# Twelve row one-hots of a router, divided among three engines in place of two

## The chip, the cores and the metric

One core of a Trainium2 chip runs the whole program. The metric is device time in microseconds for one execution; the kernel before takes 376.99 us, the median of three runs (376.7 to 377.21).

## The reference

A linear attention with a decaying state, and behind it two mixtures of experts, each with a router that sends every row to one expert. 1536 rows (2 batches of 768), 384 columns, 8 experts with 1024 hidden units; the second mixture gives each expert room for 384 rows.

```python
for t in range(S):                              # attention
    cur = einsum('bhd,bhe->bhde', u[None] * k_t, v_t)
    y[:, :, t] = einsum('bhd,bhde->bhe', r_t, state + cur)
    state = w * state + einsum('bhd,bhe->bhde', k_t, v_t)
...
e_idx = argmax(logits, axis=1)                  # each mixture
gate_w = softmax(logits)[arange(N), e_idx]
h = maximum(x[e_idx == e] @ w1[e], 0)
out[e_idx == e] = gate_w * (h @ w2[e])
```

## The kernel before

The program has five stretches: attention (to about 63 us of the profiled span), the route of layer 0, its expert tiles (about 77 to 228), the route of layer 1, its expert tiles. Each engine has its own program written out in order; semaphores join them, and nothing is reordered by a scheduler.

An expert tile is 128 rows of one expert. GpSimd gathers the rows (xg) by an indirect DMA, TensorE turns them (p_xt), ScalarE copies them to xT, TensorE multiplies by w1 (p_h, L1263), ScalarE and VectorE split the result into a high and a low part, TensorE multiplies by w2 (p_o, L1285), ScalarE scales by the gate (y_row), GpSimd scatters the rows. SyncE loads each expert's weights. In each layer the second expert's are not issued before the first gather has landed (L475).

The route turns logits into a plan. The 1536 rows lie as 12 chunks of 128 rows, one per partition. VectorE works out each row's place (pos_i, L962) and its row within its tile (row_i, then row_f, L964, which raises rows_known), the one-hot of the tile (til_oh) and that times the row's number (til_id, L969, raises place_ready). For each chunk c a one-hot of the row within the tile is made, row_oh[:, c, :], 128x128 in f16: a row of 0 to 127 (iota_b) is compared with row_f[:, c] (row_onehot, L368). VectorE makes chunks 0 to 8 (L970, row_oh_ready), GpSimd chunks 9 to 11 (onehots, L650, row_oh_pool). TensorE adds up twelve matmuls of row_oh and til_id in ids_ps (p_sl in the rows, place_ids, L1198); the sum holds, for every place of every tile, the row that goes there. VectorE makes src_idx from it (L976, raises sources_known), by which GpSimd gathers the first two tiles, then the rest of the plan up to last_tile (L993, raises plan_known), for which TensorE waits. TensorE's keep_clock matmuls (L1094, p_o<-ones_b) compute nothing that is used; they stand in its waiting times, 34 behind place_ids and 18 behind plan_known. The same one-hots serve once more for the gates (place_gates, L1210), in the first tile of each layer.

ScalarE in the route (exponentials, L764) copies the ends of the experts' tiles, takes the exponential of the shifted logits, and then waits for the plan.

Of the kernel before, what the change touches and what calls it, by code (L numbers as in the profile page):

```python
# [23 lines left out]
F16 = mybir.dt.float16  # L24
I32 = mybir.dt.int32
ALU = mybir.AluOpType
ACT = mybir.ActivationFunctionType
AX = mybir.AxisListType
P = 128
# [26 lines left out]

def chain_program(nc, rkv, kr_t, w_and_u, small, e1w1, e1w2, wg2, e2w1, e2w2, wg2_e, out):
    B, S, _, H, D = rkv.shape
    E, DM, F = e1w1.shape
    N = B * S  # L60
    T = P
    NT = N // T
# [15 lines left out]
    GATES = 3  # L78
    GSTEP = 2048.0
    NT_POOL = NT // 4  # L80
    NT_DVE = NT - NT_POOL
    WARM_SETUP, WARM_GROW, WARM_MASK, WARM_LAST, WARM_RANK, WARM_PLACE, WARM_PLAN, WARM_FIRST = 26, 8, 16, 48, 36, 34, 18, 4
    WARM_Y, WARM_LOGITS = 8, 14
    FAR = 4096.0
# [11 lines left out]
    with ctx:  # L96
        sb = lambda name, shape, dt=F32: ctx.enter_context(nc.sbuf_tensor(name, shape, dt))
        sem = lambda name: ctx.enter_context(nc.semaphore(name))
# [8 lines left out]
        iota_p = sb("iota_p", [P, P])  # L107
# [4 lines left out]
        ones_e = sb("ones_e", [P, E])  # L112
# [30 lines left out]
        with ExitStack() as of_attention:  # L143
            sa = lambda name, shape, dt=F32: of_attention.enter_context(nc.sbuf_tensor(name, shape, dt))
# [52 lines left out]
        row_f = sb("row_f", [P, NT])  # L197
        til_f = sb("til_f", [P, NT])
        row_oh = sb("row_oh", [P, NT, P], F16)
        til_oh = sb("til_oh", [P, NT, NX])  # L200
        til_id = sb("til_id", [P, NT, NX], F16)
        til_v = sb("til_v", [P, NT, GATES, NX], F16)
# [116 lines left out]
        rows_known = sem("rows_known")  # L319
        row_oh_ready = sem("row_oh_ready")  # L320
        row_oh_pool = sem("row_oh_pool")
        over_cap = sem("over_cap")
        probed = sem("probed")
        sources_known = sem("sources_known")
# [43 lines left out]
        def row_onehot(eng, c):  # L368
            return eng.tensor_scalar(row_oh[:, c, :], iota_b[:, :], row_f[:, c:c + 1], None, ALU.is_equal)
# [153 lines left out]
        def _(pool):  # L523
# [125 lines left out]

            def onehots(layer):  # L650
                pool.wait_ge(rows_known, layer + 1)
                for c in range(NT_DVE, NT):
                    row_onehot(gp, c).then_inc(row_oh_pool, 1)


            gp.indirect_dma_start(out=probe[:, :], out_offset=None, in_=wg2[:, :],
                                  in_offset=bass.IndirectOffsetOnAxis(ap=part_i[:, :], axis=0)).then_inc(probed, 16)
            onehots(0)
            pool.wait_ge(probed, 16)
            for q in range(XRING):  # L660
# [7 lines left out]
            for par in range(2):  # L668

                pool.wait_ge(x_gathered[par][0], 16 * ((last + 4 - par) >> 1))  # L670
            mark(layer_mark, layer_marked)
            onehots(1)
            pool.wait_ge(sources_known, 2)
            for par in range(AHEAD):
# [8 lines left out]
        def _(act):  # L683
            sa = nc.scalar
# [79 lines left out]
            def exponentials(layer):  # L764
                if layer == 1:

                    act.wait_ge(ranked, 2)
                    sa.activation(rk2[:, :, :], rank_ps, ACT.Relu, scale=FAR, bias=cap_far[:, :]).then_inc(over_cap, 1)
                act.wait_ge(ends_known, layer + 1)
                copy(plan_ends[layer][0:1, :], ends[0:1, 1:E + 1]).then_inc(ends_sent, 1)  # L770
                act.wait_ge(shifted, layer + 1)
                sa.activation(ex[:, :, :], dif[:, :, :], ACT.Exp).then_inc(exp_done, 1)

            def turn_x(layer, j):

                act.wait_ge(x_turned[layer], j + 1)
                copy(xT[:, :, :], p_xt[:, 0:DM].rearrange("p (c t) -> p c t", t=T)).then_inc(xT_ready[layer], 1)
# [5 lines left out]
            def tile(layer, j, par, what):  # L783
# [10 lines left out]
                if first:  # L794
# [4 lines left out]
                    .then_inc(y_scaled[layer], 1)  # L799

            exponentials(0)
            last = all_tiles(act, 0, tile, lambda: turn_x(0, 0))
            router_yT(last)
            exponentials(1)
            all_tiles(act, 1, tile, lambda: turn_x(1, 0))

        @block.vector
        def _(dve):
# [117 lines left out]
            def route(layer, lg):  # L926
# [42 lines left out]
                tt(til_id[:, :, :], til_oh[:, :, :], over_e(ids[:, :], NX), ALU.mult).then_inc(place_ready, 1)  # L969
                for c in range(NT_DVE):  # L970
                    row_onehot(nv, c).then_inc(row_oh_ready, 1)
# [115 lines left out]
        def _(pe):  # L1087
# [110 lines left out]
            def place_ids(layer):  # L1198

                pe.wait_ge(place_ready, layer + 1)  # L1200
                turns = [*range(NT_DVE - 1), *range(NT_DVE, NT), NT_DVE - 1]
                for n, c in enumerate(turns):
                    if c < NT_DVE:
                        pe.wait_ge(row_oh_ready, layer * NT_DVE + c + 1)
                    else:
                        pe.wait_ge(row_oh_pool, layer * NT_POOL + c - NT_DVE + 1)
                    last = mm(ids_ps, row_oh[:, c, :], til_id[:, c, :], start=(n == 0), stop=(n == NT - 1))  # L1207
                last.then_inc(placed, 1)

# [8 lines left out]
            def route(layer):  # L1218

                pe.wait_ge(onehot_ready, layer + 1)  # L1220
                for c in range(NT):
                    last = mm(tot_ps, ones_b[:, :], oh[:, c, :], start=(c == 0), stop=(c == NT - 1))
                last.then_inc(counted, 1)
                mm(rank_ps, before_b[:, :], oh[:, :, :], start=True, stop=False)
                for c in range(NT - 1):
                    last = mm(rank_ps[:, c + 1:NT, :], ones_b[:, :],
                              oh[:, c:c + 1, :].broadcast_to([P, NT - 1 - c, E]), start=False, stop=(c == NT - 2))
                last.then_inc(ranked, 1)
                keep_clock(p_o, WARM_RANK)
                place_ids(layer)  # L1230
                keep_clock(p_o, WARM_PLACE)
                pe.wait_ge(plan_known, layer + 1)
                keep_clock(p_o, WARM_PLAN)
# [127 lines left out]
```

## Time and profile before

| | us |
|---|---|
| median of three runs | 376.99 |
| the profiled execution | 375.66 |
| its span | 373.72 |
| TensorE busy in the span | 349.8 (94%) |
| VectorE busy | 206.2 (55%) |
| ScalarE busy | 136.9 (37%) |
| GpSimd busy | 164.8 (44%) |

The profile is of one execution. In its rows PE is TensorE's matmuls, PEld its weight loads, DVE is VectorE, ACT ScalarE, POOL GpSimd, SP SyncE; SPq and POOLq are the instruction queues of the last two. Times are microseconds from the start of the span unless they are marked ns. Names stand without buffer numbers, so w_sb is w1_sb0 or w1_sb1, and rk, id and others have lost their digits. A line can be that of a helper: L685 is ScalarE's copy, L369 the one-hot, L1094 keep_clock. An instruction whose idle time before it was ended by another has that one's name in brackets.

### The profile page before, as it was taken

Reading aid. Unit: us, or ns where it says so; the run is one execution under the profiler, and the core shown is the slowest. Engines: PE = TensorE matmul, PEld = TensorE weight load, DVE = VectorE, ACT = ScalarE, POOL = GpSimd, SP = SyncE. Lnnn points to the kernel's source line nnn. Section 1 sums busy time; section 2 is a strip of 40 time slices with the busy share of each in tenths; the row PEclk is TensorE's granted clock in tenths of the full one; section 3 lists DMA queues with packets and bytes.
Section 4 is the critical chain, followed back from the end, with each engine's and each line's share of the span. In section 5 each row is a group of like instructions: output and inputs, shape, how many; then the busy total and the mean of one; then the engine's idle time right before and its main releaser. Section 6 shows DMA issues by size and latency. Waiting matters only on the chain.

```text
span 373.7 us, 10323 instructions
## 1 busy us (share of the span) xinstructions
PE 349.8 (94%) x3278; PEld 340.3 (91%) x3279; DVE 206.2 (55%) x537; ACT 136.9 (37%) x285; POOL 164.8 (44%) x294
## 2 busy tenths in 40 slices
PE   6789999899999999999999997899999999999990
PEld 5679989789999999999999996799999999999990
DVE  5877776878885545555555593835015554155110
ACT  4567776124552122212222341034215555155210
POOL 4999981435563333332222262426224544344311
PEclk9999999899999999999999999899999999999997
DMA  7989775689994111001102401197199995681100
GB/s 246 415 341 310 284 267 200 194 282 391 390 396 146 43 43 43 30 34 43 43 26 72 177 26 34 35 336 249 44 310 350 317 350 174 258 317 37 31 23 18
DMA packets 31472, 68.41 MB, mean 183 GB/s; under 512 B 5525, under 2 KB 21188, under 8 KB 31312
## 3 DMA queue, kind: packets, MB, share of 16 engines
q1 hardware_dynamic: 27696, 57.76, 43.4%
q0 software_dynamic: 3744, 10.23, 8.4%
q8 instruction: 19, 0.31, 0.3%
q14 instruction: 13, 0.11, 0.1%
HBM read 59.15 MB, written 10.14 MB: 185 GB/s over the span
## 4 chain that ended last, share of the span: by engine, by line
PE 83%; DMA 6%; DVE 3%; POOL 3%; issue 1%; ACT 1%; SPq 1%; POOLq 0%; ACTq 0%; DVEq 0%
PE p_h L1263 37%; PE p_o L1285 29%; DMA w_sb<-in_moe_w 3%; PE p_x L1133 3%; PE p_y L1159 3%; PE p_sc L1174 3%; PE p_xt L1240 2%; DMA nat<-in_rkv 2%; PE p_y L1144 1%; PE p_o L1094 1%; PE p_kv L1123 1%; DMA xg<-x_rows,src_idx 1%; POOL prod L554 1%; POOL prod L552 1%; PE p_sl L1207 1%
## 5 line engine op out<-in xcount | busy, mean ns | idle before, releaser
L1263 PE MATMUL p_h<-xT,w_sb 128*128 128x128 f32 x1296 | 149.3, 275 | 1.5 <-ACT xT L685 1.0
L1263 PEld LDWEIGHTS p_h<-xT,w_sb 128*128 128x128 f32 x1296 | 148.3, 192 | 2.2 <-issue 1.3
L1026 DVE SCALAR_TENSOR_TENSOR h_lo<-p_h,h_hi 128x512 fp32r<-128x512 f32 x54 | 37.4, 692 | 79.1 <-ACT h_hi L788 78.0
L1043 DVE CUSTOM_DVE_ANT_0 lg_prod<-y_row,wg_all 128x384 f32<-128x384 f32 x112 | 55.7, 553 | 41.7 <-ACT y_row L798 41.6
L1285 PE MATMUL p_o<-w_hi,h_hi 128*128 x216 | 75.2, 348 | 0.0
L788 ACT ACTIVATE h_hi<-p_h 128x512 fp32r<-128x512 f32 x54 | 32.3, 598 | 112.1 <-PE p_h L1263 112.1
L1285 PE MATMUL p_o<-w_hi,h_lo 128*128 x216 | 73.0, 338 | 0.0
L1285 PE MATMUL p_o<-w_lo,h_hi 128*128 x216 | 73.0, 338 | 0.0
L595 POOL TENSOR_TENSOR dst_mark<-zeros 128x1 f32<-128x1 f32 x54 | 14.8, 273 | 106.2 <-DVE y_row L1043 67.9
L874 DVE TENSOR_TENSOR w_lo<-w_raw,w_hi 128x1024 fp32r<-128x1024 f32 x36 | 42.0, 1221 | 7.5 <-ACT w_hi L685 7.5
L595 POOL TENSOR_TENSOR src_mark<-zeros 128x1 f32<-128x1 f32 x54 | 19.7, 365 | 48.3 <-PE p_xt L1240 33.0
L798 ACT ACTIVATE y_row<-p_o,gate_slot 128x384 f32<-128x384 f32 x27 | 15.7, 582 | 68.4 <-PE p_o L1285 68.4
L1285 PEld LDWEIGHTS p_o<-w_lo,h_hi 128*128 128x128 f32 x216 | 40.7, 188 | 0.0
L1285 PEld LDWEIGHTS p_o<-w_hi,h_hi 128*128 128x128 f32 x216 | 40.6, 188 | 0.0
L1285 PEld LDWEIGHTS p_o<-w_hi,h_lo 128*128 128x128 f32 x216 | 40.6, 188 | 0.0
L685 ACT ACTIVATE w_hi<-w_raw 128x1024 fp32r<-128x1024 f32 x36 | 35.5, 1055 | 0.6 <-issue 0.6
L610 POOL DMA_INDIRECT xg<-x_rows,src_now x27 | 28.8, 1065 | 5.9 <-issue 4.1
L865 DVE COPY_PREDICATED sc<-causal,p_sc 128x1024 f32<-128x1024 int32 x12 | 16.3, 1357 | 8.9 <-PE p_sc L1174 8.8
L685 ACT ACTIVATE xT<-p_xt 128x384 f32<-128x384 f32 x29 | 14.0, 484 | 18.8 <-PE p_xt L1240 18.5
L1094 PE MATMUL p_o<-ones_b 128*128 128x128 bf16 x254 | 18.6, 239 | 0.9 <-DVE last_tile L993 0.9
L622 POOL DMA_INDIRECT x_rows<-y_row,dst_now x15 | 15.2, 1013 | 8.4 <-issue 8.4
L1094 PEld LDWEIGHTS p_o<-ones_b 128*128 128x128 bf16 x254 | 17.4, 109 | 1.1 <-DVE last_tile L993 1.1
(183 smaller groups left out, 360.1 us busy)
## 6 DMA issues: line engine op xcount, KB each, us to landing
w_sb<-in_moe_w SPq DMA_DIRECT2D x12, 1536.0 KB, 10.6
w_raw<-in_moe_w SPq DMA_DIRECT2D x12, 1536.0 KB, 10.7
nat<-in_rkv SPq DMA_DIRECT2D x11, 576.0 KB, 8.0
krT<-in_kr_by_dim SPq DMA_DIRECT2D x12, 512.0 KB, 7.0
x_rows<-x_rows SPq DMA_DIRECT2D x12, 192.0 KB, 3.0
out<-zeros SPq DMA_DIRECT2D x1, 2304.0 KB, 16.3
wg_all<-in_moe_w_gate_by_expert SPq DMA_DIRECT2D x1, 1536.0 KB, 8.0
xg<-x_rows,src_now POOLq DMA_INDIRECT x27, 4.0
```

What stands on the lines that cost most here:

```text
L595: gp.tensor_tensor(of[:, :], zeros[:, 0:1], zeros[:, 0:1], ALU.add).then_inc(signal, 1)
L610: gp.indirect_dma_start(out=xg[par][:, 0:width], out_offset=None, in_=src[:, :], in_offset=bass.IndirectOffsetOnAxis(ap=rows, axis=0))\
L685: copy = lambda o, i: sa.activation(o, i, ACT.Copy)
L788: sa.activation(h_hi[:, n * FH:(n + 1) * FH, :], p_h[n][:, :, :], ACT.Relu).then_inc(h_high[layer], 1)
L798: sa.activation(y_row[par][:, 0:DM], p_o[:, 0:DM], ACT.Copy, scale=gate_slot[layer][:, bass.ds(j, 1)])\
L865: nv.copy_predicated(sc[n % B][:, :, :, :], low, p_sc[:, :, :, :]).then_inc(masked, 1)
L874: tt(w2_lo[:, at:at + PCW], w2_raw[place][:, n * PCW:(n + 1) * PCW], w2_hi[:, at:at + PCW].bitcast(F32), ALU.subtract).then_inc(w2_ready, 1)
L1026: stt(h_lo[:, at, :], p_h[n][:, :, :], 0.0, h_hi[:, at, :].bitcast(F32), ALU.max, ALU.subtract).then_inc(h_ready[layer], 1)
L1043: last = nv.tensor_tensor_reduce(out=lg_prod[:, n, :], in0=y_row[par][:, 0:DM], in1=wg2_all[:, e, :], op0=ALU.mult, op1=ALU.add, scale=1.0 ...
L1094: mm(at[:, 0:P], ones_b[:, :], ones_b[:, :], start=(n == 0), stop=(n == count - 1))
L1263: last = mm(p_h[half][:, f, :], w1_sb[place][:, c, col:col + P], xT[:, c, :], start=(c == 0), stop=(c == DC - 1))
L1285: last = mm(p_o[:, 0:DM], lhs[:, f, :], rhs[:, here], start=(f == 0 and m == 0), stop=(f == FC - 1 and m == 2))
```

## The change

ScalarE takes four chunks, VectorE keeps five (0 to 4), GpSimd its three (9 to 11). [...] For chunks 5 to 8 it takes the square of (row_f[:, c] minus 0 to 127) into a new tile row_far, which is 0 where the one-hot is to be 1 and at least 1 elsewhere, and then, for the four at once, relu(1 - row_far). It waits for all four squares in between, and raises row_oh_act once. TensorE takes the chunks in another order and waits for the new semaphore.

```diff
-    NT_DVE = NT - NT_POOL
+    NT_ACT = NT // 3
+    NT_DVE = NT - NT_POOL - NT_ACT
...
                 sa.activation(ex[:, :, :], dif[:, :, :], ACT.Exp).then_inc(exp_done, 1)
+                act.wait_ge(rows_known, layer + 1)
+                for n in range(NT_ACT):
+                    c = NT_DVE + n
+                    sa.activation(row_far[:, n, :], iota_p[:, :], ACT.Square, scale=-1.0, bias=row_f[:, c:c + 1])\
+                        .then_inc(row_far_ready, 1)
+                act.wait_ge(row_far_ready, NT_ACT * (layer + 1))
+                sa.activation(row_oh[:, NT_DVE:NT_DVE + NT_ACT, :], row_far[:, :, :], ACT.Relu, scale=-1.0,
+                              bias=ones_e[:, 0:1]).then_inc(row_oh_act, 1)
...
-                turns = [*range(NT_DVE - 1), *range(NT_DVE, NT), NT_DVE - 1]
+                first_act, first_pool = NT_DVE, NT_DVE + NT_ACT
+                turns = [*range(NT_DVE - 2), *range(first_pool, NT), *range(first_act, first_pool), NT_DVE - 2, NT_DVE - 1]
...
+                    elif c < first_pool:
+                        pe.wait_ge(row_oh_act, layer + 1)
```

The rest of the diff declares row_far (128 x 4 x 128, f16) and the two semaphores, and keeps GpSimd's chunk numbers as they were.

TensorE in the route of layer 0, before: the last keep_clock ahead of place_ids, the twelve matmuls, and what follows (p_sl is ids_ps; in brackets the semaphores that an instruction waits for).

```order
143 L1094 MATMUL p_o<-ones_b 128x128 x36
144 L1207 MATMUL p_sl<-til_id,row_oh 128x22 [waits row_oh_ready,place_ready]
145 L1207 MATMUL p_sl<-til_id,row_oh 128x22 [waits row_oh_ready] x7
146 L1207 MATMUL p_sl<-til_id,row_oh 128x22 [waits row_oh_pool] x3
147 L1207 MATMUL p_sl<-til_id,row_oh 128x22 [waits row_oh_ready]
148 L1094 MATMUL p_o<-ones_b 128x128 x34
149 L1094 MATMUL p_o<-ones_b 128x128 [waits plan_known]
```

TensorE at the same place in the changed kernel.

```order
143 L1106 MATMUL p_o<-ones_b 128x128 x36
144 L1222 MATMUL p_sl<-til_id,row_oh 128x22 [waits row_oh_ready,place_ready]
145 L1222 MATMUL p_sl<-til_id,row_oh 128x22 [waits row_oh_ready] x2
146 L1222 MATMUL p_sl<-til_id,row_oh 128x22 [waits row_oh_pool] x3
147 L1222 MATMUL p_sl<-til_id,row_oh 128x22 [waits row_oh_act] x4
148 L1222 MATMUL p_sl<-til_id,row_oh 128x22 [waits row_oh_ready] x2
149 L1106 MATMUL p_o<-ones_b 128x128 x34
150 L1106 MATMUL p_o<-ones_b 128x128 [waits plan_known]
```

VectorE's matmuls ahead of GpSimd's have gone from eight to three, ScalarE's four stand behind GpSimd's, and VectorE's last two at the end.

ScalarE in the route of layer 0, before: from the last weight split ahead of it to its first copy of the turned rows.

```order
91 L685 ACTIVATE w_hi<-w_raw 128x1024 x2
92 L685 ACTIVATE plan_ends<-ends 1x8 [waits ends_known]
93 L772 ACTIVATE ex<-dif 128x96 [waits shifted]
94 L379 TENSOR_LOAD code [waits plan_known]
95 L379 ISA x2
96 L390 TENSOR_LOAD last_tile
97 L390 ISA x2
98 L685 ACTIVATE xT<-p_xt 128x384 [waits x_turned_l0]
```

ScalarE at the same place in the changed kernel.

```order
91 L689 ACTIVATE w_hi<-w_raw 128x1024 x2
92 L689 ACTIVATE plan_ends<-ends 1x8 [waits ends_known]
93 L776 ACTIVATE ex<-dif 128x96 [waits shifted]
94 L780 ACTIVATE row_far<-iota_p,row_f 128x128 [waits rows_known]
95 L780 ACTIVATE row_far<-iota_p,row_f 128x128 x3
96 L783 ACTIVATE row_oh<-row_far,ones_e 128x512 [waits row_far_ready]
97 L383 TENSOR_LOAD code [waits plan_known]
98 L383 ISA x2
99 L394 TENSOR_LOAD last_tile
100 L394 ISA x2
101 L689 ACTIVATE xT<-p_xt 128x384 [waits x_turned_l0]
```

Five instructions stand between the exponential and the wait for the plan. ScalarE's order has one ACT_TABLE_LOAD in either kernel, at its start. Both layers have the same rows at these places, but that TensorE keeps the route of layer 1 behind the tiles.

## Rows read from the trace of the kernel before

**Rows 1.** The page, chain that ended last: shares of the span by engine.

```profile
PE 83%; DMA 6%; DVE 3%; POOL 3%; issue 1%; ACT 1%; SPq 1%; POOLq 0%; ACTq 0%; DVEq 0%
```

**Rows 2.** The chain that ended last, route of layer 0: start us, us, what.

```profile
69.31 0.36 DVE row_oh L369
...
71.31 0.19 DVE src_idx L976
...
71.52 0.04 POOLq L662
...
72.30 3.52 DMA xg<-x_rows,src_idx
...
76.53 11.74 DMA w_sb<-in_moe_w
```

**Rows 3.** The chain that ended last, route of layer 1.

```profile
241.67 1.18 PE p_o L1094 x18
...
243.09 0.56 PE p_xt L1240 x3
```

**Rows 4.** Timeline, layer 0: start, us, engine, line, op, out<-in, count [idle before].

```profile
67.77 0.17 DVE L964 CAST row_f<-row_i 128x12 f32<-128x12 int32 x1
...
68.05 1.79 POOL L369 TENSOR_SCALAR row_oh<-iota_b,row_f 128x128 f16<-128x128 bf16 x3 [9.63 <-DVE row_f L964]
...
70.06 0.57 DVE L369 TENSOR_SCALAR row_oh<-iota_b,row_f 128x128 f16<-128x128 bf16 x3
...
70.72 0.24 DVE L369 TENSOR_SCALAR row_oh<-iota_b,row_f 128x128 f16<-128x128 bf16 x1
...
70.85 0.26 PEld L1207 LDWEIGHTS p_sl<-til_id,row_oh 128*128 128x128 f16 x5
...
76.44 0.49 ACT L685 ACTIVATE xT<-p_xt 128x384 f32<-128x384 f32 x1 [9.37 <-PE p_xt L1240]
...
88.31 3.95 PE L1263 MATMUL p_h<-xT,w_sb 128*128 128x128 f32 x33 [0.56 <-DMA w_sb<-in_moe_w]
```

**Rows 5.** Timeline, route of layer 1.

```profile
235.58 0.17 DVE L964 CAST row_f<-row_i 128x12 f32<-128x12 int32 x1
...
235.85 1.80 POOL L369 TENSOR_SCALAR row_oh<-iota_b,row_f 128x128 f16<-128x128 bf16 x3 [1.48 <-DVE row_f L964]
...
237.03 1.58 DVE L369 TENSOR_SCALAR row_oh<-iota_b,row_f 128x128 f16<-128x128 bf16 x9
...
237.72 0.57 DVE L369 TENSOR_SCALAR row_oh<-iota_b,row_f 128x128 f16<-128x128 bf16 x3
...
238.96 0.18 DVE L976 TENSOR_SCALAR src_idx<-p_sl 128x22 int32<-128x22 f32 x1 [0.27 <-PE p_sl L1207]
...
239.42 1.07 POOL L610 DMA_INDIRECT xg<-x_rows,src_idx  x1 [1.76 <-DVE src_idx L976]
```

**Rows 6.** ScalarE's groups by shape: count | busy us, mean ns | idle before.

```profile
L685 ACT ACTIVATE w_hi<-w_raw 128x1024 fp32r<-128x1024 f32 x36 | 35.5, 1055 | 0.6 <-issue 0.6
...
L798 ACT ACTIVATE y_row<-p_o,gate_slot 128x384 f32<-128x384 f32 x27 | 15.7, 582 | 68.4 <-PE p_o L1285 68.4
L740 ACT ACTIVATE sc<-ident,bonus 128x128 f32<-128x128 f32 x48 | 15.4, 390 | 7.5 <-DVE bonus L851 7.5
L685 ACT ACTIVATE xT<-p_xt 128x384 f32<-128x384 f32 x29 | 14.0, 484 | 18.8 <-PE p_xt L1240 18.5
...
L685 ACT ACT_TABLE_LOAD x1 | 1.3, 1283 | 0.7 <-PEq L1351 0.7
L685 ACT ACTIVATE pk_ps<-pk 128x512 f32<-128x512 f32 x1 | 0.6, 602 | 0.0
```

**Rows 7.** ScalarE's timeline in attention: the four diagonals of one step.

```profile
9.38 1.28 ACT L740 ACTIVATE sc<-ident,bonus 128x128 f32<-128x128 f32 x4
```

**Rows 8.** Windows, layer 0: stretch, length, PE, PEld, DVE, ACT, POOL busy, clock, DMA, GB/s.

```profile
72.00:73.00 1.00, 1.00 (x14) 1.00 (x12) 0.89 (x5) 0.00 (x0) 0.70 (x1) 0.54 0.10 22
...
75.00:76.00 1.00, 0.88 (x9) 0.70 (x8) 0.90 (x4) 0.00 (x0) 0.00 (x0) 0.75 0.40 121
```

More of the change, by code:

```diff
@@ L199, in chain_program @@
         row_oh = sb("row_oh", [P, NT, P], F16)
+        row_far = sb("row_far", [P, NT_ACT, P], F16)
         til_oh = sb("til_oh", [P, NT, NX])
@@ L321, in chain_program @@
         row_oh_pool = sem("row_oh_pool")
+        row_far_ready = sem("row_far_ready")
+        row_oh_act = sem("row_oh_act")
         over_cap = sem("over_cap")
@@ L651, in onehots @@
                 pool.wait_ge(rows_known, layer + 1)
-                for c in range(NT_DVE, NT):
+                for c in range(NT - NT_POOL, NT):
                     row_onehot(gp, c).then_inc(row_oh_pool, 1)
@@ L1204, in place_ids @@
                         pe.wait_ge(row_oh_ready, layer * NT_DVE + c + 1)
+                    elif c < first_pool:
+                        pe.wait_ge(row_oh_act, layer + 1)
                     else:
-                        pe.wait_ge(row_oh_pool, layer * NT_POOL + c - NT_DVE + 1)
+                        pe.wait_ge(row_oh_pool, layer * NT_POOL + c - first_pool + 1)
                     last = mm(ids_ps, row_oh[:, c, :], til_id[:, c, :], start=(n == 0), stop=(n == NT - 1))
```

## The prediction

> **What bounds the kernel now.** I read the chain that ended last first. TensorE's work makes up 83% of it [rows 1], nearly all of it the two expert loops and attention. The change touches neither; it touches the two short stretches, one ahead of each expert loop, in which the router decides which row goes where. The pieces of the chain there (layer 0 in [rows 2], layer 1 in [rows 3]) show that the row one-hots stand on it in both. In layer 0 it goes from the one-hots (row_oh) through the twelve small matmuls into p_sl and src_idx at 71.31 to the first gather, whose rows are there at 75.82 (72.30 + 3.52); that lets SyncE issue the second expert's weights, and these hold the second tile until 88.31 [rows 2, 4]. In layer 1 it goes on through the rest of the plan, which follows src_idx on VectorE, to the warm-up matmuls at 241.67 and the first turn of x at 243.09 [rows 3]. After both the chain is TensorE's dense work, so what the routing gives up should come off the end.
>
> Next the timeline of the two stretches [rows 4, 5]. VectorE makes its nine one-hots in a row. In layer 0 the ninth starts at 70.72 and ends at 70.96; a look into the stretch shows three that start at 70.06 and take 0.57 together, so one starts every 0.165 us (0.57 less 0.24, over two), and the one at 70.06, four steps before the ninth, is the fifth: it ends at 70.30. In layer 1 the nine end at 238.61 (237.03 + 1.58), and the fifth starts at 237.72 and ends at 237.96. From the ninth's end to the start of src_idx, which needs all twelve matmuls, it is 0.35 in both layers (70.96 to 71.31, 238.61 to 238.96). GpSimd's three are long done: 69.84 (68.05 + 1.79) and 237.65 (235.85 + 1.80). So VectorE's one-hots end last, and the matmul that waits for the ninth sets src_idx.
>
> **What is taken away.** VectorE makes five one-hots in place of nine. Its last ends 0.66 earlier in layer 0 (70.96 less 70.30) and 0.65 in layer 1 (238.61 less 237.96). Everything on VectorE behind them (the scan of used, src_idx, the plan, the gates) keeps its place in the queue. If nothing else comes late, the gain is 1.31 us.
>
> **What is added.** Four one-hots go to ScalarE: four Squares of 128x128 with a bias per partition, then, after a wait for all four, one Relu over 128x512. Neither stands in the trace, so I take the nearest rows. The diagonals of attention are also four ScalarE instructions of 128x128 with a per-partition operand, and take 1.28 in all [rows 7]. For the Relu there is a plain copy of 512 columns, 602 ns, and the price of a per-partition operand: y_row, which has one, takes 582 ns at 384 columns where xT, without, takes 484 [rows 6]. That makes 0.70. The bounds: below, the bare 0.60 for the Relu; above, four Squares with no overlap at the diagonals' mean of 390 ns (1.56 instead of 1.28) and a Relu as dear as the 1024-column copy, 1055 ns [rows 6]. I take 1.28 and 0.70, since shape and operands match there. The page "ScalarE: Activation LUTs" of the Trainium skill, section "What ACT_TABLE_LOAD costs", puts an ACTIVATE with a pointer bias at about 280 ns and 0.833 ns per column; an estimate by it is 0.71 for the Relu, and the sum would be the same.
>
> When do they start? ScalarE waits for rows_known, as GpSimd does, and GpSimd starts 0.11 after row_f has ended (67.77 + 0.17, 68.05) [rows 4]. ScalarE is free: its next instruction in layer 0 is xT at 76.44, after 9.37 idle [rows 4], so what is queued behind its new waits (the load of the tile code, then xT) has over 6 us of cover. With the same 0.11, and 0.05 for each hand-over (half of that 0.11; GpSimd's is the slowest that these rows show):
> Layer 0: start 68.05, Squares to 69.33, Relu 69.38 to 70.08, seen by TensorE at 70.13.
> Layer 1: row_f ends at 235.75, start 235.86, Squares to 237.14, Relu 237.19 to 237.89, seen at 237.94.
>
> **What is moved.** TensorE now takes three of VectorE's, GpSimd's three, ScalarE's four, and VectorE's last two. It takes them in order, so VectorE's last two stand behind the wait for ScalarE, and behind them the warm-up matmuls and src_idx. GpSimd's come earlier in the order than before, yet are not late: its three end at 69.84 and 237.65, VectorE's third at about 69.97 and 237.63. Ready matmuls follow each other every 0.041 (five weight loads in 0.26, of 0.10 each [rows 4]). From ScalarE's signal the sixth starts 5 x 0.041 = 0.20 later: at 70.33 in layer 0, where VectorE's fifth allows 70.35; a tie, and the whole 0.66 stays. In layer 1 it is 238.14 where VectorE's allows 238.01; before it was 238.66 (0.05 after the ninth's end), so 0.52 stays.
>
> **Does it reach the end?** Layer 0: GpSimd passes its wait for sources_known at 71.52, as soon as src_idx is there, and the gather starts 0.74 after it [rows 2]. Nothing else is seen to hold it, so I move the gather, its landing, the weights and the second tile by 0.66. The first tile, which TensorE starts when the gathered rows are turned, moves too; it ends 0.56 before the weights land [rows 4]. Layer 1: plan_known, the warm-up and the turn move by 0.52. The sum is 0.66 + 0.52 = 1.18 us. The profiled execution took 375.66 with a span of 373.72, and would take about 374.5; against the median of 376.99, from which I forecast, 375.8.
>
> A difference of 0.2% (0.75 us) is about what a measurement of this kernel can tell from no change; 1.18 is 0.31%.
>
> **Rival A: ScalarE becomes the late one.** With the upper bounds its chain is 0.28 + 0.35 = 0.63 longer. Layer 0 then has its sixth matmul at 70.96 instead of 71.01 before, layer 1 at 238.77 instead of 238.66: nothing is left, 377.0. Half of it, 0.31 per layer, leaves 0.37 + 0.21 = 0.58, 376.4. For it: the Relu stands behind all four Squares, and there is no slack over VectorE in either layer. Against: the diagonals match in shape, partition operand and memory.
>
> **Rival B: layer 0's gain is swallowed.** Something other than src_idx may free the gather at 72.30. For it: in layer 1 the gather starts 0.28 after src_idx has ended (238.96 + 0.18, 239.42), in layer 0 0.81 (71.49 to 72.30) [rows 2, 5]. Against: GpSimd's own wait is passed at 71.52, and the DMA rings stand at 0.10 from 72 to 73 [rows 8]. Then only 0.52 is won: 376.5.
>
> **Rival C: slower, by table loads on ScalarE.** If Square were not held beside Exp, Relu and Copy, a load would stand ahead of the Squares in each layer, 1283 ns by the row of the one load at the start [rows 6]. TensorE would see ScalarE's set at 71.41 and 239.22, the sixth matmul would start at 71.61 and 239.42, 0.60 and 0.76 later than before: 378.4. It turns from gain to loss where ScalarE comes 0.68 late in layer 0 and 0.52 in layer 1. Against: Copy, Exp and Relu alternate in the trace with one load [rows 6], and the built order of the changed kernel has no second. The same page of the skill, section "Table sets: the hidden batching unit", says that functions are loaded in named sets and each switch to another set costs a load and a drain, about 2.66 us; by that figure the loss would be near 4 us. It doesn't name Square among the set of Exp, and no row here shows a Square.
>
> **Rival D: TensorE's clock falls elsewhere.** The granted clock was 0.54 from 72 to 73 and 0.75 from 75 to 76 in layer 0 [rows 8], that is, between those it was at 1.2 GHz, over warm-up matmuls that hide it, after TensorE had idled ahead of p_sl. The dense work now starts 0.66 earlier. If such a stretch of some 3 us lay over it, up to half, 1.5 us, would be lost, less the 0.56 of slack in layer 0: 376.7 to 377.3. Against: the idle time ahead of p_sl is unchanged, and the dip was over by 76, where the first tile would begin at about 76.5.
>
> **How the numbers follow.** Forecast 375.8 (375.3 to 376.2 with the spread of the runs): 0.68. A 0.14, B 0.08, C 0.04, D 0.06. Faster by over 0.2% means under 376.24: all of the forecast and a little of A, 0.69. Within 0.2%: the rest of A, B and half of D, 0.24. Slower: C and half of D, 0.07. The range runs from 375.1 (both layers bound by VectorE, 1.31, and 0.6 for the spread between executions, of which the profiled one lay 1.3 below the median) to 376.8, which takes in B and the milder half of A.
>
> **What would show it.** Right: VectorE's five one-hots end about 70.30 and 237.96; four Squares in about 1.28 from 68.05, Relu of about 0.70; src_idx at 70.65 and 238.44; the gather at about 71.65; weights landing near 87.6; the first turn of layer 1 about 1.2 earlier. Wrong: a matmul into p_sl whose idle time is ended by ScalarE's row_oh well after VectorE's fifth (A, or C with a load in front of it); a gather still at 72.30 (B); a granted clock of 0.5 over p_h or p_o (D).

## The result: 374.64 us, 0.61% under the kernel before

| | before | after |
|---|---|---|
| median of six executions, us | 376.93 (376.54 to 377.51) | 374.64 (374.26 to 375.10) |
| ratio, with its 95% interval | | 0.9939 [0.9926, 0.9951] |
| the profiled execution, and its span | 375.66, 373.72 | 374.26, 372.3 |

The change made the kernel faster, as forecast, but by 2.29 us between the medians instead of 1.18, and the time lies below the range (375.1 to 376.8). The two profiled executions are 1.40 us apart. Four executions of the batches below took 508 to 1214 us; they stand in no median, mean or interval here. So there are two questions: what the route gave, and where the rest of the 2.29 is from.

The shares of the chain that ended last have not moved against [rows 1]:

```profile
PE 83%; DMA 6%; DVE 3%; POOL 3%; issue 1%; ACT 1%; SPq 1%; POOLq 0%; ACTq 0%; DVEq 0%
```

The chain after, route of layer 0 (start us, us, what), as in [rows 2]:

```profile
70.43 0.19 DVE src_idx L988
...
70.65 0.04 POOLq L666
...
71.43 3.50 DMA xg<-x_rows,src_idx
...
75.64 11.79 DMA w_sb<-in_moe_w
```

The same steps stand in the same order. The gather again starts 0.74 after the end of GpSimd's wait, and takes 3.50 for 3.52. All of it is 0.87 to 0.89 earlier than before, the second expert's weights, which land at 87.43, among it. Part of that is not the change: row_f, which nothing of the change touches, starts 0.23 earlier (67.54 for 67.77 in [rows 4]). So the route is read from row_f on.

The timeline after, layer 0 (start us, us, engine, line, op, out<-in, count, idle before in brackets), as in [rows 4]:

```profile
67.54 0.17 DVE L976 CAST row_f<-row_i 128x12 f32<-128x12 int32 x1
...
67.75 1.28 ACT L780 ACTIVATE row_far<-iota_p,row_f 128x128 f16<-128x128 f32 x4 [0.90 <-DVE row_f L976]
67.82 1.79 POOL L373 TENSOR_SCALAR row_oh<-iota_b,row_f 128x128 f16<-128x128 bf16 x3 [9.65 <-DVE row_f L976]
...
69.00 1.07 DVE L373 TENSOR_SCALAR row_oh<-iota_b,row_f 128x128 f16<-128x128 bf16 x5
69.06 0.72 ACT L783 ACTIVATE row_oh<-row_far,ones_e 128x512 f16<-128x512 f16 x1
69.54 0.69 PEld L1222 LDWEIGHTS p_sl<-til_id,row_oh 128*128 128x128 f16 x12 [1.77 <-DVE til_id L981]
...
70.43 0.18 DVE L988 TENSOR_SCALAR src_idx<-p_sl 128x22 int32<-128x22 f32 x1 [0.27 <-PE p_sl L1222]
```

The same in layer 1, as in [rows 5]:

```profile
234.75 0.17 DVE L976 CAST row_f<-row_i 128x12 f32<-128x12 int32 x1
234.96 0.17 DVE L979 TENSOR_TENSOR til_f<-pos_i,row_i 128x12 f32<-128x12 int32 x1
234.96 1.28 ACT L780 ACTIVATE row_far<-iota_p,row_f 128x128 f16<-128x128 f32 x4 [1.29 <-DVE row_f L976]
235.03 1.80 POOL L373 TENSOR_SCALAR row_oh<-iota_b,row_f 128x128 f16<-128x128 bf16 x3 [1.47 <-DVE row_f L976]
...
236.21 0.92 DVE L373 TENSOR_SCALAR row_oh<-iota_b,row_f 128x128 f16<-128x128 bf16 x5
236.27 0.72 ACT L783 ACTIVATE row_oh<-row_far,ones_e 128x512 f16<-128x512 f16 x1
...
237.48 0.18 DVE L988 TENSOR_SCALAR src_idx<-p_sl 128x22 int32<-128x22 f32 x1 [0.27 <-PE p_sl L1222]
```

From the start of row_f to that of src_idx it was 3.54 in layer 0 and 3.38 in layer 1; it is 2.89 and 2.73. The route gave 0.65 in each layer, 1.30 together, which is VectorE's four one-hots and no less: TensorE doesn't wait for ScalarE. ScalarE's set is done at 69.78 and 236.99, VectorE's fifth one-hot at 70.07 and 237.13. In layer 1 it is close. The last three of the twelve weight loads there, from a look at 237.20 to 237.22:

```profile
237.11 0.17 PEld L1222 LDWEIGHTS p_sl<-til_id,row_oh 128*128 128x128 f16 x3
```

The last of them, of 0.10, starts at 237.18 (237.11 + 0.17 - 0.10), 0.05 after VectorE's fifth.

ScalarE's new groups (count | busy us, mean ns | idle before), beside those of [rows 6]:

```profile
L780 ACT ACTIVATE row_far<-iota_p,row_f 128x128 f16<-128x128 f32 x8 | 2.6, 390 | 2.2 <-DVE row_f L976 2.2
L783 ACT ACTIVATE row_oh<-row_far,ones_e 128x512 f16<-128x512 f16 x2 | 1.4, 721 | 0.1
L689 ACT ACT_TABLE_LOAD x1 | 1.3, 1283 | 0.7 <-PEq L1366 0.7
```

The Squares cost what the diagonals cost, 390 ns each and 1.28 for four; the Relu 0.72, for an estimate of 0.70. There is one table load, as before.

And the chain of layer 1 after the plan, as in [rows 3], 1.48 and 1.49 earlier than before, of which 0.83 was there at row_f of this layer:

```profile
240.19 1.18 PE p_o L1106 x18
...
241.60 0.56 PE p_xt L1255 x3
```

### The profile page after: what moved, and what is told of

Its sections match the earlier page's. It is cut to its first block, busy times and chain, and to the rows that moved or that the text cites. A ratio compares the mean times of both kernels' runs of the same rounds, so it can differ in the third digit from the quotient of the medians.

```text
span 372.3 us, 10325 instructions
## 1 busy us (share of the span) xinstructions
PE 349.4 (94%) x3278; PEld 340.2 (91%) x3279; DVE 204.8 (55%) x529; ACT 140.8 (38%) x295; POOL 165.3 (44%) x294
## 4 chain that ended last, share of the span: by engine, by line
PE 83%; DMA 6%; DVE 3%; POOL 3%; issue 1%; ACT 1%; SPq 1%; POOLq 0%; ACTq 0%; DVEq 0%
PE p_h L1278 38%; PE p_o L1300 30%; DMA w_sb<-in_moe_w 3%; PE p_x L1145 3%; PE p_y L1171 3%; PE p_sc L1186 3%; PE p_xt L1255 2%; DMA nat<-in_rkv 2%; PE p_y L1156 1%; PE p_o L1106 1%; PE p_kv L1135 1%; DMA xg<-x_rows,src_idx 1%; POOL prod L558 1%; POOL prod L556 1%; POOL sc L565 1%
```

## The experiments

Theory 1: each route gives 0.65 and nothing else happens; what is left of the 2.29 is a difference between executions. Theory 2: a further gain of about 1 us lies somewhere else. Each kernel stood beside the kernel before on the same chip: e1 to e4 on one, e5 to e12 on another.

**The two kernels again.** No edit; the kernel before once, the changed kernel three times (e2, e5 and e11).

> The kernel before, unchanged. Theory 1 (the change gains 0.65 us in each route and nothing else, 1.3 in all; the remaining 1.0 of the 2.29 between the medians is a difference between executions): ratio 1.000, and a profiled span anywhere between 373.7 and about 375, with the route stretches as in the profile of before. Theory 2 (the change gains a further 1.0 us outside the route stretches): ratio 1.000 too, but the profiled span sits near 375, that is 377.0 less the 2 us around a span, and a stretch outside the routes is about 1 us longer than in the changed kernel.

> The changed kernel, once more beside the kernel before on one chip. Theory 1: 1.3 us under the kernel before, ratio 0.9965. Theory 2: 2.3 us under it, ratio 0.994.

The kernel before beside itself: 0.9994 [0.9972, 1.0015]. The changed kernel: 0.9962 [0.9944, 0.9980], medians 375.18 and 376.57, 1.39 us apart. That is near theory 1's number. The 33 executions of the kernel before on this chip reach from 374.92 to 378.10, six times as wide as the three from which I forecast. The two profiles show the same route as the two earlier ones: 3.54 and 3.38 in the kernel before, 2.89 and 2.73 in the changed one. The profiled span of e1, 374.3, lies within theory 1's 373.7 to 375, and 0.7 under theory 2's 375. The traces decide more. Here the spans are cut at the starts of row_f and src_idx (us; two profiles of the kernel before, four of the changed kernel: the first, e2, e5, e11):

| | before | changed |
|---|---|---|
| start to row_f, layer 0 | 67.77, 68.38 | 67.54, 68.10, 67.82, 67.98 |
| row_f to src_idx, layer 0 | 3.54, 3.54 | 2.89 in all four |
| src_idx to row_f of layer 1 | 164.27, 164.18 | 164.32, 164.80, 164.10, 164.57 |
| row_f to src_idx, layer 1 | 3.38, 3.38 | 2.73 in all four |
| src_idx to the end | 134.76, 134.82 | 134.85, 134.80, 134.85, 134.86 |

No stretch outside the routes is 1 us shorter in the changed kernel; the largest differences there are between profiles of one kernel. In these executions theory 2 is wrong.

**One layer at a time.**

```diff
-    NT_ACT = NT // 3
-    NT_DVE = NT - NT_POOL - NT_ACT
+    ACTS = (4, 0)        # (0, 4) in the other
+    NT_ACT = max(ACTS)
+    DVES = [NT - NT_POOL - a for a in ACTS]
```

The rest of the edit takes these counts by layer.

> The change in layer 0 alone; layer 1 has nine one-hots on VectorE and none on ScalarE. Theory 1: 0.65 us under the kernel before, ratio 0.9983, src_idx of layer 0 about 2.89 after the start of row_f, that of layer 1 3.38 as before. Theory 2: 0.65 or 1.65, according to the layer in which the further gain lies.

> The change in layer 1 alone; layer 0 has nine one-hots on VectorE and none on ScalarE. Theory 1: 0.65 us under the kernel before, ratio 0.9983, src_idx of layer 0 3.54 after the start of row_f, that of layer 1 2.73. Theory 2: 0.65 or 1.65, and with the run of layer 0 alone the two add up to 2.3.

0.9980 [0.9965, 0.9996] with layer 0 alone, 0.9979 [0.9963, 0.9996] with layer 1 alone: 0.75 and 0.79 us of 376.57, where theory 1 says 0.65, and neither 1.65; together 1.54, where theory 2 says 2.3. The traces are sharper than the times. In the kernel with layer 0 alone src_idx stands 2.89 after row_f in layer 0 and 3.38 in layer 1; with layer 1 alone 3.54 and 2.72. Each layer gives its own 0.65, and neither touches the other. Layer 1 of the kernel with layer 0 alone:

```profile
235.37 0.17 DVE L979 CAST row_f<-row_i 128x12 f32<-128x12 int32 x1
...
236.82 1.57 DVE L374 TENSOR_SCALAR row_oh<-iota_b,row_f 128x128 f16<-128x128 bf16 x9
...
238.75 0.18 DVE L991 TENSOR_SCALAR src_idx<-p_sl 128x22 int32<-128x22 f32 x1 [0.27 <-PE p_sl L1226]
```

**The changed kernel a third time.** The first batch left one more thought, theory 3: the mean granted clock of TensorE had been a little higher in the changed kernel.

> The changed kernel a third time. Theory 1 (1.3 us by the routes, the rest spread between executions): ratio 0.9965. Theory 2 (a further gain of about 1 us): ratio 0.994. Theory 3 (the routes give 1.3, and the stretches in which TensorE is granted 1.2 GHz come less often in the changed kernel, since its mean granted clock was 0.984 in fifteen executions and 0.981 in 33 of the kernel before): ratio near 0.9955 and again a mean granted clock about 0.003 above that of the kernel before.

0.9955 [0.9941, 0.9969], medians 374.67 and 376.46. Between theory 1 and theory 3 this decides nothing; theory 2's 0.994 lies just outside the interval.

**ScalarE's work added, nothing taken from VectorE.**

```diff
-    NT_DVE = NT - NT_POOL - NT_ACT
+    NT_DVE = NT - NT_POOL
+    ACT_FROM = NT_DVE - NT_ACT
...
-                sa.activation(row_oh[:, NT_DVE:NT_DVE + NT_ACT, :], row_far[:, :, :], ACT.Relu, scale=-1.0,
+                sa.activation(row_spare[:, :, :], row_far[:, :, :], ACT.Relu, scale=-1.0,
```

> ScalarE makes its four one-hots into a spare tile, while VectorE still makes all nine and TensorE takes those. If the gain is VectorE's four one-hots and ScalarE's work costs nothing there, the ratio is 1.000 and src_idx stays 3.54 (layer 0) and 3.38 (layer 1) after the start of row_f. If ScalarE's work disturbs VectorE or TensorE, it is later.

0.9995 [0.9984, 1.0006], and the route is as before, 3.54 and 3.38. In layer 0:

```profile
68.08 0.17 DVE L978 CAST row_f<-row_i 128x12 f32<-128x12 int32 x1
...
69.54 1.73 DVE L375 TENSOR_SCALAR row_oh<-iota_b,row_f 128x128 f16<-128x128 bf16 x9
69.59 0.72 ACT L785 ACTIVATE row_spare<-row_far,ones_e 128x512 f16<-128x512 f16 x1
...
71.62 0.18 DVE L990 TENSOR_SCALAR src_idx<-p_sl 128x22 int32<-128x22 f32 x1 [0.27 <-PE p_sl L1221]
```

VectorE's nine take the 1.73 that they took in the kernel before (69.23 to 70.96) with ScalarE at work beside them. So the gain is what VectorE gives up, and ScalarE's part is free here.

**ScalarE made late.** A second Relu stands ahead of the real one.

```diff
                 act.wait_ge(row_far_ready, NT_ACT * (layer + 1))
+                sa.activation(row_spare[:, :, :], row_far[:, :, :], ACT.Relu, scale=-1.0, bias=ones_e[:, 0:1])
```

> The changed kernel with ScalarE's Relu done twice, first into a spare tile, so that its set comes about 0.63 later (0.72 less 0.09 of overlap). By the order of the matmuls (ScalarE's four, then VectorE's last two, 0.041 apart) the last weight load moves from VectorE's fifth to ScalarE's signal plus 0.2: src_idx about 0.5 later in layer 0 and 0.6 in layer 1 than in the changed kernel, 1.1 us in all, ratio to the kernel before 0.9995. If TensorE's order costs nothing, the delay is under 0.35 in each.

0.9992 [0.9981, 1.0004]: most of the gain is gone. src_idx comes 3.32 after row_f in both layers, 0.43 later than in the changed kernel in layer 0, 0.59 in layer 1, where 0.5 and 0.6 were expected; 0.22 and 0.06 of the gain are left. In layer 1 of this kernel:

```profile
239.56 0.93 DVE L374 TENSOR_SCALAR row_oh<-iota_b,row_f 128x128 f16<-128x128 bf16 x5
...
240.25 0.70 ACT L785 ACTIVATE row_oh<-row_far,ones_e 128x512 f16<-128x512 f16 x1
241.01 0.21 PEld L1224 LDWEIGHTS p_sl<-til_id,row_oh 128*128 128x128 f16 x6 [0.56 <-ACT row_oh L785]
...
241.43 0.18 DVE L990 TENSOR_SCALAR src_idx<-p_sl 128x22 int32<-128x22 f32 x1 [0.87 <-PE p_sl L1224]
```

VectorE's fifth one-hot is done at 240.49, yet TensorE stands until ScalarE's set is there (240.95), with VectorE's last two queued behind it; then six weight loads of 0.10 follow in 0.21, so one starts every 0.022 ((0.21 less 0.10) / 5). This is rival A's mechanism, brought about on purpose, and its price is about right.

**Five on ScalarE, four on VectorE.**

```diff
+    ACTS = (5, 5)
```

The rest is as in the kernels with one layer.

> Five one-hots on ScalarE, four on VectorE, three on GpSimd. A fifth Square adds 0.29 and 128 columns of Relu 0.11 to ScalarE's chain, VectorE's shrinks by 0.165. If the division of the change lies at the balance, ScalarE is now last: src_idx 0.37 later than in the changed kernel in layer 0, 0.45 in layer 1, ratio to the kernel before about 0.999. If VectorE still bounds, src_idx is 0.165 earlier in each.

0.9972 [0.9961, 0.9983]; the mean, 375.65, is 0.67 us above that of the changed kernel over e5 and e11 (standard error 0.16). ScalarE is last: src_idx stands 3.14 after row_f in both layers, 0.25 and 0.41 later than with four (0.37 and 0.45 were expected). What is left of the gain is 0.40 and 0.24. So five is past the balance; three on ScalarE was not run. In layer 1:

```profile
237.69 0.77 DVE L374 TENSOR_SCALAR row_oh<-iota_b,row_f 128x128 f16<-128x128 bf16 x4
...
238.05 0.83 ACT L786 ACTIVATE row_oh<-row_far,ones_e 128x640 f16<-128x640 f16 x1
...
238.93 0.24 PEld L1226 LDWEIGHTS p_sl<-til_id,row_oh 128*128 128x128 f16 x7 [0.46 <-ACT row_oh L786]
```

**TensorE's idle time filled.** Theory 3 needs a place where the clock can cost something. The idle 1.6 us ahead of p_sl in layer 0 seemed to be it, so 24 more keep_clock matmuls went there, in the kernel before (e9) and in the changed one (e10); e12 has ten more behind plan_known as well.

```diff
-                keep_clock(p_o, WARM_RANK)
+                keep_clock(p_o, WARM_RANK if layer else 60)
...
-                keep_clock(p_o, WARM_PLAN)            # e12 only
+                keep_clock(p_o, WARM_PLAN if layer else 28)
```

> The kernel before with 60 instead of 36 keep_clock matmuls ahead of place_ids in layer 0, which fills most of the 1.6 us in which TensorE idles there. Theory 3 (a stretch at 1.2 GHz follows that idle time in some executions, falls on the first tile in some of those, and costs time there): the profile shows no 0.5 between 70 and 85 us, the mean granted clock is 0.003 to 0.005 above that of the kernel before, and the mean time 0.3 to 0.5 us lower. Theory 1 (the clock plays no part): times and clock as the kernel before, ratio 1.000.

> The changed kernel with 60 instead of 36 keep_clock matmuls ahead of place_ids in layer 0. Theory 3: less than the changed kernel by up to 0.3 us (it has fewer such stretches to lose), ratio to the kernel before 0.995, no 0.5 between 70 and 85 us in the profile. Theory 1: as the changed kernel, 0.9960 to 0.9965.

> The changed kernel a fourth time, on the chip of the other three. Theory 3: mean granted clock 0.003 above that of the kernel before, ratio 0.9955 to 0.996. Theory 1: the same clock, ratio 0.9965.

> As the changed kernel with 60 keep_clock matmuls ahead of place_ids in layer 0, and 28 instead of 18 behind plan_known there, which shortens TensorE's wait for the first gather (1.0 us where the clock was full). Theory 3: no slower than the kernel with the 60 alone, and without a stretch at 1.2 GHz over the first tile. If the ten more matmuls outlast the gather, the first turn starts later by up to 0.5 us, which the 0.56 of slack ahead of the second tile hides.

The kernel before with the filling: 0.9995 [0.9984, 1.0006]. Theory 3's signs are there in part. The clock is 1.00 from 70 to 86 us, but so it is in e1, without the filling. The mean granted clock was 0.9847 over twelve executions, for 0.9808 in the sixteen of the kernel before, as expected. The mean time is 0.24 lower (standard error 0.20), between theory 1's zero and theory 3's 0.3 to 0.5, so it decides nothing. The changed kernel with the filling: 0.9950 [0.9937, 0.9963], five executions; without it, on the same chip: 0.9960 [0.9947, 0.9974], six; with ten more: 0.9965 [0.9953, 0.9978], six, and no fall over the first tile in its profile. These can't be told apart, so no version is shown to beat the changed kernel. The profile of e10 also contradicts the place that theory 3 named. Its TensorE in layer 0:

```profile
70.19 0.75 PE L1222 MATMUL p_sl<-til_id,row_oh 128*128 128x22 f16 x12 [0.28 <-DVE row_oh L373]
...
73.39 1.18 PE L1106 MATMUL p_o<-ones_b 128*128 128x128 bf16 x18 [0.55 <-DVE last_tile L1005]
75.95 0.55 PE L1255 MATMUL p_xt<-ident,xg 128*128 128x128 f32 x3 [1.37 <-DMA xg<-x_rows,src_idx]
...
77.20 7.24 PE L1278 MATMUL p_h<-xT,w_sb 128*128 128x128 f32 x48 [0.49 <-ACT xT L689]
```

and two of its windows (stretch, length, then busy times of PE, PEld, DVE, ACT, POOL, the granted clock, DMA share, GB/s):

```profile
78.00:80.00 2.00, 2.00 (x12) 2.00 (x11) 1.91 (x2) 0.00 (x0) 1.89 (x2) 0.50 0.95 310
80.00:82.00 2.00, 2.00 (x14) 2.00 (x13) 0.00 (x0) 0.20 (x1) 1.00 (x1) 0.64 1.08 403
```

The idle time ahead of p_sl is down to 0.28, and still the clock is at 1.2 GHz over the first tile, whose 48 matmuls take 7.24 where they take 5.62 in the changed kernel:

```profile
76.23 5.62 PE L1278 MATMUL p_h<-xT,w_sb 128*128 128x128 f32 x48 [0.49 <-ACT xT L689]
```

Idle time of 0.55 and 1.37, in the wait for the plan and for the first gather, is still ahead of it. The changed kernel's fourth run had the lowest mean clock of all its groups, 0.9795, and yet 0.9960. So the expectation that the changed kernel has the higher mean clock failed there.

## Why the prediction was right and wrong

**Right: what bounds the route, and that its end moves with it.** VectorE's last one-hot set src_idx, and taking four away moved src_idx by 0.65 in each layer, in every profile of it. The gather, the weights and, in layer 1, the plan and the first turn followed. Rival B (a gather held by something else) falls: it starts 0.99 after src_idx before and 1.00 after (72.30 less 71.31, 71.43 less 70.43).

**Right: ScalarE's prices, and no second table load.** 1.28 and 0.72 for 1.28 and 0.70. Rival C falls by the single load in the trace. The page "ScalarE: Activation LUTs" of the Trainium skill, section "What ACT_TABLE_LOAD costs", gives an estimate of 0.71 for the Relu; the trace has 0.721, and 0.705 where it follows another ACTIVATE in e7. The 2.66 us for a load with its drain, for which I named another section of that page, stand in this one too; no run here has a second load.

**Wrong in size: when ScalarE starts, and the step between matmuls.** These two terms made ScalarE last in layer 1 in my sum, by 0.13 (238.14 against 238.01), so that 0.52 was left. I gave ScalarE GpSimd's 0.11 after row_f's end. It starts 0.04 after (67.71 to 67.75, 234.92 to 234.96), while GpSimd needs its 0.11 again. With 0.03 instead of 0.05 between Squares and Relu, and 0.02 more for the Relu, that is 0.07 in all, not enough. The rest is the 0.041 from one ready matmul to the next. I read it from five weight loads in 0.26, but they were not all ready: the last starts at 71.01 (70.85 + 0.26 - 0.10), 0.05 after the ninth one-hot's end. Where all are ready, in e7, it is 0.022, and five steps take 0.11, not 0.20. So ScalarE allows the last matmul at 237.98 (235.75, and then 0.04, 1.28, 0.03, 0.72, 0.05 and 0.11), VectorE's fifth at 238.01. VectorE is last by 0.03, and layer 1 gives 0.65. The sum should have been 1.30, not 1.18. The other end, 1.31 with both layers bound by VectorE, was the right one.

**Wrong: the base and the spread.** This step put the time outside the range. I took the sum from 376.99, the median of three executions that lay within 0.51 of each other, and set aside the profiled execution's 375.66, from which it would have given 374.5. Over the three batches the kernel before has a mean of 376.50 (95 executions, the eleven of e1 among them), standard error 0.07; the changed kernel of 375.04 (26 executions of e2, e5 and e11), standard error 0.14. The gain is 1.46, give or take 0.15 (one standard error of the difference), of which 1.30 is seen in the routes; by batch it is 1.23, 1.71 and 1.41. The later medians of the changed kernel, 375.18, 374.67 and 375.14, lie about the lower end of my range, not in its middle. By these means the 0.77 between my 375.8 and 375.04 is 0.49 of base (376.99 less 376.50), 0.12 of the two terms above, and 0.16 that the spread can hold. In the first comparison the six executions of the kernel before lay 0.43 above that mean and the six of the changed kernel 0.40 below; with 1.46 that makes the 2.29. A further gain of 1 us is not what the later runs show. The 0.99 by which 2.29 exceeds the routes stands in no stretch of the two first profiles either; whether those first twelve were drawn that way by chance or by something of that occasion is open.

**Rival D** was not seen over a tile in the changed kernel's own four profiles, but its price is real: in e10 the first tile takes 1.62 more (7.24 less 5.62), for my 1.5. Theory 3, that the change makes such stretches rarer, is neither shown nor excluded: mean clock 0.9837, 0.9831 and 0.9795 in the three batches, for 0.9807, 0.9803 and 0.9808 in the kernel before. The mean is also a poor sign. It runs over the whole span, and a good part of what lowers it costs nothing: in the changed kernel's profile the clock is at 0.50 at the end, where TensorE has nothing left to do.

```profile
368.00:370.00 2.00, 0.00 (x0) 0.00 (x0) 0.00 (x0) 0.00 (x0) 0.00 (x0) 0.50 0.00 0
```

## What to carry to other kernels

Where several engines make equal pieces that one engine takes in order, the gain of moving pieces is read from the last end alone, and it stops where another engine becomes last: here four pieces moved at 0.165 each on VectorE, and a fifth was already too many. A chain of instructions on an idle engine costs nothing until its signal, plus what is queued behind the wait for it, passes the old last end; time that point to 0.1 us, with the hand-over of that engine and not of another, and with steps read from rows in which nothing waits. And with a gain near 0.3%, take the base from many executions, or forecast a difference, since three that agree within 0.14% may still lie 0.5 us off the mean.

## What the runs showed of the hardware

After the same release by VectorE, ScalarE's first instruction starts 0.03 or 0.04 after the end of row_f and GpSimd's 0.10 to 0.12, in both layers and every profile in which both wait for it.

Two executions of one kernel can differ by 3 us (374.92 and 378.10 above), and one source of that is seen in a trace. In the kernel with ScalarE late the granted clock fell over the first tile of layer 0 (windows as above, then the rows of TensorE):

```profile
76.00:78.00 2.00, 1.49 (x8) 1.17 (x9) 1.97 (x5) 0.49 (x1) 0.78 (x2) 0.54 0.41 59
78.00:80.00 2.00, 2.00 (x10) 2.00 (x11) 2.00 (x2) 0.00 (x0) 1.92 (x2) 0.50 0.89 267
...
82.00:84.00 2.00, 2.00 (x16) 2.00 (x15) 0.12 (x1) 0.60 (x1) 0.00 (x0) 0.75 1.06 401
```

```profile
76.23 0.90 PE L1257 MATMUL p_xt<-ident,xg 128*128 128x128 f32 x3 [1.55 <-DMA xg<-x_rows,src_idx]
...
77.84 8.05 PE L1280 MATMUL p_h<-xT,w_sb 128*128 128x128 f32 x48 [0.28 <-ACT xT L690]
```

TensorE had run its keep_clock matmuls at 2.4 GHz, so that they ended early, and had idled 1.55 for the gather; then the 48 matmuls of the tile took 8.05 instead of 5.62, 2.4 us more. The loss reaches the next layer: its row_f starts 166.96 after src_idx of layer 0 here and 165.52 in e10, for 164.10 to 164.80 in the changed kernel. That can be worth more than this change. In the profiled executions of the kernel before and of the changed one the slow stretch lay over the keep_clock matmuls ([rows 8]; 0.50 from 72 to 74 after), and the first turn waited for the gather all the same. The program alone doesn't decide it: the kernel before has a clock of 1.00 from 70 to 86 in its second profile (e1). Nor is some idle time enough: in e1, e2, e3, e6, e9 and e11 the keep_clock matmuls also ran at 2.4 GHz, TensorE idled 0.89 to 1.06 for the gather, and the first tile took its 5.62. What decides is not shown.

In layer 1 the keep_clock matmuls stand on the chain [rows 3], and a slow stretch over them is not hidden. In e6 (windows, then TensorE):

```profile
240.00:242.00 2.00, 2.00 (x23) 2.00 (x22) 1.62 (x8) 0.00 (x0) 1.07 (x1) 0.51 0.00 0
```

```profile
239.97 4.69 PE L1108 MATMUL p_o<-ones_b 128*128 128x128 bf16 x52
244.89 0.54 PE L1254 MATMUL p_xt<-ident,xg 128*128 128x128 f32 x3 [0.22 <-issue]
```

The first turn starts 4.66 after src_idx (240.23 to 244.89), for 4.13 in the kernel before (238.96 to 243.09).
